# Unused TensorE products during the first inversion and ahead of the experts, and route products two substitution steps later

### What is the reference?

```python
# attention: B, H, S, D = 4, 8, 768, 48
k_n = k / (np.linalg.norm(k, axis=-1, keepdims=True) + 1e-06)
for t in range(S):
    kt, vt, bt = (k_n[:, :, t], v[:, :, t], beta[:, :, t, None])
    y[:, :, t] = np.einsum('bhd,bhde->bhe', q[:, :, t], state)
    v_old = np.einsum('bhde,bhd->bhe', state, kt)
    state = state + bt[:, :, :, None] * np.einsum('bhd,bhe->bhde', kt, vt - v_old)
# dense network: x (3072 x 384), w_in (384 x 2048), w_out (2048 x 384)
h = x @ w_in
x = np.maximum(0.01 * h, h) @ w_out
# experts: E = 8, F = 1024
logits = x @ w_gate
e_idx = np.argmax(logits, axis=1)
gate_w = softmax(logits)[np.arange(N), e_idx]
eom = 1.0 / (1.0 + np.exp(-(x @ w_output_gate)))
for e in range(E):
    mask = e_idx == e
    h = np.maximum(x[mask] @ w1[e], 0.0)
    out[mask] = gate_w[mask, None] * eom[mask, e, None] * (h @ w2[e])
```

### Which lines change?

ScalarE copies the route result behind the third substitution step instead of the first, and the turned weights behind the fifth instead of the third; TensorE issues the products and transposes at the same places. A new helper issues products of 512 columns into a bank of PSUM whose content nothing reads. Seven of them stand ahead of the first substitution step and start when 41 of the 65 inversion steps are done; five stand behind the last rank products, and four between the reading of the plan and the transposes of the first tile.

```diff
@@ ScalarE
             for s in range(STAGES):
                 solve(0, s)
-                if s == 0:
+                if s == 2:
                     act.wait_ge(wroute_mm, 1)
                     act.copy(route_t, hp[:, 0, :]).then_inc(route_copied, 1)
-                if s == 2:
+                if s == 4:
                     act.wait_ge(route_turned, 1)
                     act.copy(wout[:, :, DM:DM + NL].rearrange("p (c j) n -> p c j n", c=4),
                              hp[:, 1, :].rearrange("p (j c n) -> p c j n", j=4, c=4)[:, :, :, 0:NL]).then_inc(weights_ready, 1)
@@ TensorE
+            def keep_busy(count, held, moving):
+
+                for n in range(count):
+                    pe.matmul(hp[:, 1, :], held, moving, start=True, stop=True)
+
@@
                 scores(score_banks(4 + s), s, qts).then_inc(q_mm, 1)
+            pe.wait_ge(q_copied, 4)
+            pe.wait_ge(inv_step, INV - 24)
+            keep_busy(7, mk[:, 0, :], views["mk"][:, 0:512])
             for s in range(STAGES):
                 solve(0, s)
-                if s == 0:
+                if s == 2:
                     route_products()
-                if s == 2:
+                if s == 4:
                     pe.wait_ge(route_copied, 1)
@@
             ranks(NG)
+            keep_busy(5, win[:, 0, 0:P], win[:, 0, 0:512])
@@
             pe.wait_ge(plan_step, PLAN)
             first_tiles = experts_tiles(pe, 0)
             pe.sem_inc(transposed, 1)
+            keep_busy(4, win[:, 0, 0:P], win[:, 0, 0:512])
             transpose_tile(0)
```

### What does the profiler show before the change?

The page is one execution under the profiler, slowest core; times in us unless marked ns, Lnnn a source line. Parts: engine busy times, 40 slices in busy tenths (PEclk is TensorE's granted clock), DMA queues, the critical chain, the costliest instruction groups (busy, mean ns, idle before and its releaser), DMA issues.

```text
span 1102.9 us, 22266 instructions
## 1 busy us (share of the span) xinstructions
PE 1042.9 (95%) x9497; PEld 813.4 (74%) x9497; DVE 339.3 (31%) x768; ACT 182.2 (17%) x358; POOL 285.8 (26%) x419
## 2 busy tenths in 40 slices
PE   6379998999999999999999999999599999999996
PEld 5278687687777788688768776776487878788784
DVE  6622253253624444252616210312211111111110
ACT  4212121121311121122102110110001101010100
POOL 0307601850096007710482000101312101101010
PEclk8579998999999999999999999999799999999998
DMA  6754210520501141022000066000245241011110
GB/s 140 188 133 130 58 30 11 107 57 3 116 1 33 27 82 34 1 59 49 11 1 30 7 243 238 29 0 15 94 147 201 96 148 36 28 41 33 40 36 11
DMA packets 65938, 75.80 MB, mean 69 GB/s; under 512 B 23119, under 2 KB 53553, under 8 KB 65824
## 3 DMA queue, kind: packets, MB, share of 16 engines
q1 hardware_dynamic: 58480, 50.77, 18.4%
q0 software_dynamic: 6912, 23.63, 5.9%
q10 hardware_dynamic: 464, 0.20, 0.1%
HBM read 58.55 MB, written 11.83 MB: 64 GB/s over the span
## 4 chain that ended last, share of the span: by engine, by line
PE 93%; DVE 4%; issue 1%; DMA 1%; ACT 0%; POOL 0%; SPq 0%; DVEq 0%; POOLq 0%
PE x2p L1038 24%; PE hp L1018 23%; PE x2p L1141 14%; PE hp L1151 13%; PE att L971 3%; PE att L962 3%; PE att L905 2%; PE att L987 2%; PE att L982 2%; PE att L937 2%; DVE arena L287 1%; DVE arena L291 1%; PE hp L1125 1%; PE hp L905 1%; PE hp L997 1%
## 5 line engine op out<-in xcount | busy, mean ns | idle before, releaser
L1038 PE MATMUL x2p<-wout,late 128*128 128x400 f32 x768 | 265.8, 502 | 0.0
L1038 PEld LDWEIGHTS x2p<-wout,late 128*128 128x128 f32 x768 | 144.0, 190 | 104.4 <-issue 0.2
L1141 PEld LDWEIGHTS x2p<-arena 128*128 128x128 f32 x1344 | 156.9, 194 | 8.1 <-ACT arena L609 1.0
L1141 PE MATMUL x2p<-arena 128*128 128x128 f32 x1344 | 157.2, 278 | 0.6 <-ACT arena L609 0.6
L1151 PE MATMUL hp<-arena 128*128 128x384 f32 x448 | 149.1, 486 | 0.0
L1018 PE MATMUL hp<-arena,win 128*128 128x256 f32 x576 | 132.7, 387 | 1.6 <-DVE arena L639 1.6
L1018 PE MATMUL hp<-late,win 128*128 128x256 f32 x576 | 128.6, 381 | 0.0
L1018 PEld LDWEIGHTS hp<-arena,win 128*128 128x128 f32 x576 | 109.4, 193 | 18.1 <-issue 1.7
L1151 PEld LDWEIGHTS hp<-arena 128*128 128x128 f32 x448 | 82.9, 190 | 51.9
L1018 PEld LDWEIGHTS hp<-late,win 128*128 128x128 f32 x576 | 108.4, 190 | 16.2
L727 DVE SCALAR_TENSOR_TENSOR late<-late 128x512 f32<-128x512 f32 x96 | 73.8, 769 | 146.0 <-ACT late L543 145.6
(11 more groups left out here) (145 smaller groups left out, 802.7 us busy)
## 6 DMA issues: line engine op xcount, KB each, us to landing
arena<-in_w SPq DMA_DIRECT2D x8, 1536.0 KB, 16.8
arena<-in_w POOLq DMA_DIRECT2D x8, 1536.0 KB, 9.3
arena<-slots SPq DMA_DIRECT2D x29, 193.0 KB, 2.4
arena<-in_qt SPq DMA_DIRECT2D x12, 384.0 KB, 6.6
late<-in_w_out_t SPq DMA_DIRECT2D x6, 512.0 KB, 5.5
win<-in_w_in SPq DMA_DIRECT2D x6, 512.0 KB, 4.3
wout<-in_w_out SPq DMA_DIRECT2D x4, 768.0 KB, 5.7
arena<-in_kt SPq DMA_DIRECT2D x7, 384.0 KB, 4.8
```

Of the source, the lines that this page charges most:

```text
L1038: ins = pe.matmul(x2p[:, t, 0:DM + NL], ht[:, f, t * P:(t + 1) * P], wout[:, f, :], start=(f == 0), stop=(f == NF1 - 1))
L1141: ins = pe.matmul(x2p[:, m // 4, (m % 4) * P:(m % 4 + 1) * P], w1_sb[e % NW][:, k, m * P:(m + 1) * P], xt2[:, k, :], start=(k == 0), stop= ...
```

### What were the times without the change?

| what | value |
|---|---|
| time, median of 3 runs | 1104.72 us (1102.81 to 1104.79) |
| the profiled execution | 1104.59 us, span 1102.9 us, mean granted clock 0.964 |
| TensorE busy | 1042.9 us, 95% |
| TensorE's share of the chain that ended last | 93% |
| granted clock, 36 to 44 us | 0.50 |
| granted clock, 44 to 48, 48 to 52, 52 to 60 us | 0.50, 0.68, 1.00 |
| granted clock, 64 to 72, 72 to 76, 76 to 80 us | 0.50, 0.69, 1.00 |
| granted clock, 774 to 778, 778 to 790, 790 to 792 us | 0.95, 0.50, 0.68 |
| last step of the first inversion starts | 41.16 us |
| end of the rank products, plan ready, first tile's load issued | 774.5, 779.4, 781.6 us |

### What was predicted before the run?

TensorE was taken to bound the kernel, waiting or on a lowered clock where it changes. About 6.5 us from the first stretch and 2.8 at the transition were put at 9 in total, giving 1095.5 us (1090 to 1101.5).

### Faster or slower?

Run time stayed within half a per cent, down by 0.37%.

Over 20 executions each, the changed kernel takes 1102.48 us (1099.9 to 1106.27) and the kernel before 1106.77 us (1102.81 to 1113.07), a ratio of 0.9963 with a 95% interval of 0.9947 to 0.9978. That is 4.3 us less, where 9 us had been forecast from 1104.72 us. The kernel before had been timed three times when the forecast was made; with 20 executions its median is 2 us higher and its spread 10 us wide.

The account below looks back on a forecast made before the run.

Parts of the forecast that it names:

- The seven products cost nothing and the first step starts at full clock: Before the first substitution step: seven unused products end near 42.5 us, inside the idle time; step and copies save 1.2 us.
- Route products at full clock, 4.84 to 2.5 us: Route products among the first substitution steps: at full clock they take 2.5 us instead of 4.84, 2.3 us saved.
- Fifth and sixth steps 3.5 us shorter: Fifth and sixth substitution steps until the outputs: 4 us saved if the clock holds, counted as 3.5.
- Five and four products fit into the idle time at the transition: Transition idle, 10.13 us: five (4.3 us) end before the plan is ready, four (3.4 us) before the tile lands.
- a late first tile: Transition: nine unused products delay the first tile a microsecond or two; with seven overrunning the inversion, 1107.5 us; slower 0.04.
- 2.8 us saved at the first tile: First expert tile's 48 records: 5.6 us instead of 8.09; with the transposes, 2.8 us saved.

### Why was the prediction too large?

The forecast was 1095.5 us (1090 to 1101.5); the direction was right, and the gain was half as large, 4.3 us instead of 9. The main cause is that the clock did not stay up: raised under the seven unused products near 39 us, it fell again near 45.8 us, as the first substitution step ended, and the moved route products took 5.04 us where 2.5 had been forecast. Two further terms, 3.5 us at the later steps and 2.8 us at the first expert tile, made the work there faster and turned into waits.

The measured 4.3 us come from two places, and a third takes some back. The first stretch is shorter: from the first substitution step to the dense network it took 39.6, 43.3 and 46.5 us in three traces with unchanged instructions and 38.9 us in one with products too small to matter, 42.1 on average, and 39.9 and 38.0 us, 38.9 on average, in two with the seven products and the move. That is some 3 us, or 1.7 without the 46.5, which is of the slowest of its kernel's twelve executions. From there to the last rank products it is 2.6 us shorter, by a shift of instruction positions that was not forecast (691.1 us on average in four traces without products ahead of the first step, 688.5 in six with them); seven products of 8 columns, which do no work to speak of, shorten it as much (688.8 us). The transition costs 1.1 to 2.5 us (330.1 and 331.5 us from the last rank products to the end with its nine products, 329.0 without). The sum, 1.8 to 4.6 us, is an estimate from few traces that agrees with the 4.3 measured. So that the forecast had the direction right is in good part luck: without the 2.6 us of the shift some 1.7 of the 4.3 would be left. Timed by themselves, the seven products bring the whole gain: with them alone the kernel took 1102.1 against 1107.7 us; with the route products and transposes moved and nothing else it took 1104.3, and the two do not add up.

The forecast's own terms add up to 6.6 and, with the tile, to 9.4 us; it rounded them to 6.5 and 9. That changes nothing in what follows.

**The seven products cost nothing and the first step starts at full clock: right.** They ended 1.8 us ahead of the first step, which took 1.55 us instead of 2.77.

**Route products at full clock, 4.84 to 2.5 us: wrong, this is the step that failed.** The forecast took a raised clock as kept. It fell near 45.8 us, as the first step ended, and the route products took 5.04 us, because their move to behind the third step put them where the clock was down. The second and third steps lost as well what the first had won: together they took 5.6 us from start to end instead of 4.2. From the start of the first step to that of the fourth it was 12.1 us instead of 12.2, though four transposes no longer stood in it, and the forecast had counted 3.5 us there (2.3 for the route products, 1.2 for the first step).

The runs point to the idle time of 1.8 us behind the unused products. With nine products instead of seven, the route products left behind the first step and nothing else changed, it was 0.5 us, the clock held till 51 us and the route products took 2.78 us. In four traces with seven products and 1.6 to 2.4 us of idle time the clock fell between 43.5 and 46.5 us; in the one of them that has the route products in the same place they took 3.86 us. That is one trace against four, with a clear difference, but nine products are also more work than seven, and the two were not separated. Whether nine products would have saved the forecast is open too: the clock fell at 51 us there with the route products at 45 to 48 us, and with these moved only small products would stand in their place. Filling the gaps between the later steps with more products did not help (1109.1 against 1107.4 us).

**Fifth and sixth steps 3.5 us shorter: the mechanism was there, the gain was not.** The clock does rise again at 56 us, under the later route products, and it is up through most of the sixth step. But that step then waited 2.44 us for instructions, and the outputs started 26.8 us after the first step instead of 27.1. The gain had turned into a wait that ends at nearly the same time in both traces (66.22 and 66.51 us), with the DMA engines fully busy (share 1.07 in 64 to 68 us). That this wait is the queue of the DMA engines was not tested, and the agreement may be chance: in the sixth step of the eight other traces it was absent in four and took 0.7 to 3.9 us in the rest. With the move alone it took 0.7 us and the outputs started 23.2 us after the first step, 4 us earlier than before; but 1.4 us were left of that at the dense network, since the diagonal products between had 4.2 us of such waits instead of 1.0.

**Five and four products fit into the idle time at the transition: the five do, the four do not.** The four began at 779.6 us on a clock that had fallen meanwhile, took 5.4 us instead of 3.4, and ended at 785 us; the tile, loaded from 780.49 us, needs 2.4 us to land by the page, so it lay ready from about 782.9. The forecast had named a late first tile as a way to the other side. But this delay is not what the transition cost: with the nine products alone the four took 3.7 us and ended as the tile landed, and that kernel lost the most there (331.5 us against 329.0).

**2.8 us saved at the first tile: the tile was faster, the kernel was not.** Its first layer took 5.62 instead of 8.09 us, and TensorE then waited 2.45 us for the second tile, whose load waits till the padding rows of seven experts are written. Before, that load landed as the first layer ended, so the transition had no slack, and the forecast had left this out. In the seven traces without the nine products the first layer took anything from 6.97 to 8.37 us, and from the last rank products to the end it was 328.8 to 329.2 us all the same: the second tile's load set the pace or landed just as the layer ended, and a faster first layer brought nothing. That load was issued 17.6 to 17.9 us after the start of the last rank products in those seven, and 18.9 us in both traces with the nine, because the last padding rows took 4.0 us to land instead of 2.7 to 3.0. This 1 us is the cost of the transition in the changed kernel; why the padding rows took longer is open. The whole change without its nine products took as long as with them (ratios 0.9964 and 0.9963). With the nine products alone the kernel had a ratio of 1.0019 to the kernel before; with them and the second tile loaded after its own padding rows only, 0.9965.

**The base of the sum.** All terms were taken from one trace, whose first stretch was the shortest of three with the same instructions there, and from a median of three executions that was 1 to 3 us below the later ones. Measured from the later median, the forecast gain would have given some 1097.8 us, still far below the 1102.5 measured. Executions of the kernel before spread from 1100.4 to 1113.2 us.

### What carries over to other kernels?

See whether unused products end where the real work begins: with an idle time of 1.8 us behind them the clock was lost again, with 0.5 us (and two products more) it held, though the kernel's time did not show the difference here (ratios 0.9950 and 0.9955). Before a faster tile or step is counted as a gain, look at when the next one's load lands; if it lands just in time, the gain becomes a wait until the load is moved too. When a change adds instructions, let a second kernel add as many that do no work: here they alone moved a stretch by 2.6 us. And where the clock changes within a stretch, take several traces of it: here one and the same stretch took 39.6, 43.3 and 46.5 us.

### What did the runs show of the hardware?

Small products outrun the supply of instructions. The 256 diagonal products of the third part are issued in runs that break every 128 matmuls, with waits of 1.9 to 2.5 us in ten traces, while 128 of them take 1.3 to 1.4 us. The page of the kernel before has 65 packets and 1.06 MB on an instruction queue, that is 16 KB each. The Trainium skill, "Runtime: NRT & Kernel Launch", section "Instruction fetch mechanics", says that instructions are fetched in blocks of 16 KiB, 256 instructions; the traces agree with both. It also says that the cost of crossing a block is "mostly hidden"; here each crossing among these small products cost about 2 us, and which piece of the program paid it changed when 14 matmul records were added 140 us earlier. Adding or removing instructions can so move a stretch that they do not touch, here by 2.6 us.

The same instructions met the clock differently from one execution to the next: after the route products it held through the fifth step in the kernel before (step four took 1.55 us at 55.90 us), but was down in the fourth (2.77 us) in both kernels with only the transition changed. The Trainium skill, "TensorE: Matmul & The Clock Gate", part 1, says of the clock's rise at the start of a kernel that its point varies from run to run of the same kernel. These traces show it of a rise within the kernel (near 50.6 us before, near 51.9 in the other two) and, by more, of a fall. Three or more traces of the same kernel would be needed to put a number on what that costs.
